# Doubled keys sent right behind their rounding, fewer transfers ahead of the first decay row, kept value halves loaded behind their own stores

## The diff under test

Three things change. ScalarE issues `double_k` directly behind `k_hi` instead of behind the copies of kept value units and the fourth block of turned probabilities. Two of the four loads of head 0's q and k are issued by ScalarE instead of SP, and the load of head 0's v stands behind the decay loads instead of before them. The first two loads of kept value units stand ahead of the loads of four weight blocks instead of behind them and behind the waits on all stores; each load waits for the store of its own unit.

```diff
@@ -397,6 +397,8 @@
             def load_early(n):
 
                 t0, w = TILES[ORDER1[n // U1]]
+                kept = U1 * ORDER1[n // U1] + n % U1
+                sp.wait_ge(s_vst[kept % 2], 16 * (kept // 2) + 16)
                 need(sp, s_g, n - 1)
                 sp.dma_start(vbuf[:, n % 2, 0:w], h_d[n % U1, :, t0:t0 + w]).then_inc(s_vld[n % 2], 16)
 
@@ -419,14 +421,15 @@
                     store_early(early_unit(g)[0])
 
             sp.dma_start(fl, f_d).then_inc(s_f, 16)
-            load_qk(0)
+            for a, src in enumerate((q_d, k_d)):
+                sp.dma_start(raw[0:REST, 0, 4, a, :], src[0, 4 * P:S, :]).then_inc(s_raw[0], 16)
             load_qk(1)
-            load_v(0)
             sp.wait_ge(s_dec, 4)
             sp.dma_start(cum_d, cs).then_inc(s_cum, 16)
             sp.wait_ge(s_cum, 16)
             load_decay(0)
             load_decay(1)
+            load_v(0)
             load_v(1)
             load_qk(2)
             for s in STEPS:
@@ -452,13 +455,11 @@
                 for c in parts_:
                     load_part(c)
 
+            load_early(0)
+            load_early(1)
             loads_for(CUT_FIRST)
             loads_for(CUT_GO[0])
             x_stored(NH)
-            for i in range(2):
-                sp.wait_ge(s_vst[i], 16 * N_EARLY // 2)
-            load_early(0)
-            load_early(1)
             for ti in range(len(ORDER1)):
                 for j in range(U1):
                     n = U1 * ti + j
@@ -597,6 +598,9 @@
 
         @block.scalar
         def _(act):
+            for a, src in enumerate((q_d, k_d)):
+                act.dma_start(raw[:, 0, 0:4, a, :], src[0, 0:4 * P, :].rearrange("(c p) d -> p c d", p=P)
+                              ).then_inc(s_raw[0], 16)
             act.wait_ge(s_dec, 1)
             nc.scalar.activation(lf, fl, ACT.Ln).then_inc(s_dec, 1)
             act.wait_ge(s_const, 5)
@@ -694,11 +698,11 @@
                 pt_hi(s - 1, 1)
                 pt_hi(s - 1, 2)
                 k_hi(s + 1)
+                double_k(s + 1)
                 early(s - 1, 4)
                 early(s - 1, 5)
                 early(s, 0)
                 pt_hi(s - 1, 3)
-                double_k(s + 1)
                 q_hi(s + 1)
                 exps(s, 3)
                 pt_hi(s - 1, 4)
```

## The program it belongs to

```python
def _attn_ref(q, k, v, f):              # (4, 8, 576, 64)
    scores = scale * np.matmul(q, k.transpose(0, 1, 3, 2))
    cum = np.cumsum(np.log(np.clip(f, 0.0001, 1.0)), axis=-1)
    decay = cum[:, :, :, None] - cum[:, :, None, :]
    scores = np.where(causal, -1000000000.0, scores + decay)
    scores = scores - np.max(scores, axis=-1, keepdims=True)
    attn = np.exp(scores)
    attn = attn / (np.sum(attn, axis=-1, keepdims=True) + 1e-09)
    return np.matmul(attn, v)

# x: attention output as (2304, 512); d_ff 1536, then 2048
gate = 1.0 / (1.0 + np.exp(-(x @ w_gate)))
x = (gate * (x @ w_val)) @ w_out
h = x @ w_in
g = np.where(h > 0.0, h, np.exp(np.minimum(h, 0.0)) - 1.0)
return g @ w_out2
```

## The kernel as it stood

| what | value |
|---|---|
| median of 3 runs | 1120.13 us |
| the profiled execution: its time, its span | 1118.46 us, 1116.7 us |
| TensorE (PE) busy | 1060.5 us, 95% of the span |
| VectorE (DVE), ScalarE (ACT), GpSimd (POOL) busy | 522.0, 435.7, 278.7 us |
| mean granted TensorE clock | 0.98 of full speed |
| share of the chain that ended last: PE | 89% |
| the same: all DMA, of it `k<-k` (the doubled keys) | 5%, 4.1% |

### Its profile

How to read it: one execution, slowest core, us unless ns; L and a number is a source line. 1 busy time by engine, 2 the same in 40 slices (tenths; PEclk the granted TensorE clock), 3 DMA queues, 4 the chain that set the end, 5 groups by cost and what they waited for, 6 DMA issues and landing times.

```text
span 1116.7 us, 14749 instructions
## 1 busy us (share of the span) xinstructions
PE 1060.5 (95%) x5392; PEld 904.1 (81%) x5392; DVE 522.0 (47%) x1080; ACT 435.7 (39%) x934; POOL 278.7 (25%) x489
## 2 busy tenths in 40 slices
PE   4777799999999899999999999999999999999998
PEld 3666688888887688888899888888888888888887
DVE  4676777676764353423232243443343343333343
ACT  3666677777876122222222111222222232222232
POOL 3576766766664220200000012100000000000000
PEclk9888899999999899999999999999999999999999
DMA  6566787876874541513211233220020020010010
GB/s 157 151 186 180 194 205 207 240 209 194 227 185 138 167 141 49 168 49 117 72 57 48 67 113 104 66 86 1 1 66 10 1 66 5 1 48 5 1 38 19
DMA packets 126935, 112.79 MB, mean 101 GB/s; under 512 B 64592, under 2 KB 87120, under 8 KB 126864
## 3 DMA queue, kind: packets, MB, share of 16 engines
q1 hardware_dynamic: 124304, 107.14, 33.9%
q10 hardware_dynamic: 2560, 4.72, 1.4%
HBM read 78.72 MB, written 28.39 MB: 96 GB/s over the span
## 4 chain that ended last, share of the span: by engine, by line
PE 89%; DMA 5%; DVE 2%; ACT 1%; issue 1%; SPq 1%; POOL 0%; DVEq 0%; POOLq 0%; ACTq 0%
PE ps L988 19%; PE ps L990 19%; PE ps L989 19%; PE ps L1099 17%; PE ps L983 6%; DMA k<-k 4%; PE ps L964 4%; PE ps L948 3%; PE ps L949 2%; PE ps L926 1%; DVE pt L752 1%; DVE probs L792 1%; ACT pt L644 1%; PE ps L978 0%; DMA decay<-cum_scratch 0%
## 5 line engine op out<-in xcount | busy, mean ns | idle before, releaser
L989 PE MATMUL ps<-acts,wgo 128*128 128x512 f32 (+1 forms) x460 | 169.3, 368 | 0.0
L990 PE MATMUL ps<-acts,wgo 128*128 128x512 f32 (+1 forms) x460 | 169.2, 368 | 0.0
L988 PE MATMUL ps<-acts,wgo 128*128 128x512 f32 (+1 forms) x460 | 169.2, 368 | 0.0
L752 DVE TENSOR_TENSOR hid<-gval,hid 128x512 fp32r<-128x512 f32 (+1 forms) x140 | 90.6, 647 | 90.0 <-ACT hid L739 51.4
L988 PE MATMUL ps<-acts,wv 128*128 128x512 f32 (+1 forms) x340 | 131.8, 388 | 0.0
L1099 PE MATMUL ps<-wgo,hid 128*128 128x512 f32 x540 | 130.8, 390 | 0.0
L990 PE MATMUL ps<-acts,wv 128*128 128x512 f32 (+1 forms) x340 | 125.7, 370 | 0.0
L989 PE MATMUL ps<-acts,wv 128*128 128x512 f32 (+1 forms) x340 | 125.5, 369 | 0.0
L737 ACT ACTIVATE sig<-ps 128x512 f32<-128x512 f32 (+1 forms) x80 | 44.5, 556 | 198.6 <-PE ps L990 198.6
L894 DVE TENSOR_SCALAR sig<-sig 128x512 f32<-128x512 f32 (+1 forms) x80 | 32.1, 401 | 186.3 <-ACT sig L737 186.3
L1099 PEld LDWEIGHTS ps<-wgo,hid 128*128 128x128 f32 x540 | 100.8, 188 | 20.4
(11 more groups left out here) (77 smaller groups left out, 1795.3 us busy)
## 6 DMA issues: line engine op xcount, KB each, us to landing
decay<-cum_scratch SPq DMA_DIRECT2D x64, 288.0 KB, 4.4
xp<-x_scratch SPq DMA_DIRECT2D x48, 256.0 KB, 3.9
x_scratch<-xo SPq DMA_DIRECT2D x64, 144.0 KB, 3.1
val_scratch<-gval SPq DMA_DIRECT2D x36, 256.0 KB, 3.8
vbuf<-val_scratch SPq DMA_DIRECT2D x36, 256.0 KB, 2.6
stage<-in_moe_w_out_dram SPq DMA_DIRECT2D x28, 256.0 KB, 3.6
k<-k ACTq DMA_DIRECT2D x32, 144.0 KB, 3.1
raw<-in_q_dram SPq DMA_DIRECT2D x32, 128.0 KB, 4.4
```

The costliest lines, as they stand in the source:

```text
L752: return nc.vector.tensor_tensor(dst, src, hi_part.bitcast(F32), ALU.subtract)
L988: nc.tensor.matmul(o, w(0), x(0), start=start, stop=False)
L989: nc.tensor.matmul(o, w(0), x(1), start=False, stop=False)
L990: return nc.tensor.matmul(o, w(1), x(0), start=False, stop=stop)
```

## A guess before measuring

The prediction took TensorE, busy 95% of the span, as the bound, with only its gaps to win. It summed 2.2 + 1.8 + 0.2 - 1.3 - 1.0 = 1.9 us, so 1118.2 us, range 1112.5 to 1121.8 us.

## Measured

The edit hardly moved the run time (+0.36%).

The changed kernel takes 1123.27 us (median of 8 runs, 1120.28 to 1125.95), the kernel before 1119.28 us on the same chips (8 runs, 1117.79 to 1121.33). The ratio is 1.0036, 95% interval 1.0020 to 1.0052: some 4 us slower. The profiled execution of the changed kernel is the fastest of its 8, 1120.28 us with a span of 1118.5 us, so its trace holds 1.8 us of the loss (before: span 1116.7 us); the rest has to be found in medians.

A forecast was written before the change was run, and what follows sets the result against it.

The forecast's parts named there:

- Eight heads on the chain give 2.2 us: Heads until about 135 us: issuing the doubled keys right behind the rounding wins 0.3 us of each wait, 2.2 us booked.
- four later ones 1.8 us: Heads with value groups: earlier doubled keys close a gap of 0.48 us in four heads on the chain, 1.8 us won.
- an estimated 0.3 us in some four heads: Heads copying a kept value unit without a key wait: ScalarE's exposed issue delays TensorE's last turn, 1.3 us lost.
- A higher granted clock in the first heads: First heads: the way to a faster result than forecast, no size given; chance of faster 0.34.
- the opening: Start of the kernel: cumulated row stored at 7.02 us though its data were ready at 6.81 us; about 0.2 us won.
- The weights at the change of layers: Change of layers: two kept value loads issue ahead of the weights, lengthening TensorE's wait by about 1.0 us with the shared queue.
- The way to slower that the prediction named: Weights wait 5.2 us for kept values, nine heads lose 3.0 us, against 4.2 us won: 1124.1 us; chance of slower 0.08.

## Afterwards

### Why the prediction was wrong

The main cause of the loss is the doubled keys, the transfer that copies a head's rounded keys to the other partitions, sent right behind their rounding. Put into the old kernel alone, this move took 1121.75 us against 1117.6 us, ratio 1.0044 (1.0028 to 1.0059); with the kept value loads put back in their old place the changed kernel was still at 1.0034 (1.0014 to 1.0053). It cost in two ways. In the first heads, before the value groups begin, TensorE's waits fell, but its products ran longer at a lower granted clock; in the heads with value groups, nine new waits outweighed the key waits saved. The second cause is the kept value loads ahead of the weights: alone 1119.66 us against 1117.6 us, ratio 1.0020 (1.0004 to 1.0037); the profiles of this kernel and of the changed one take 779.3 and 779.6 us from the last head's second block of scores to the end, those of the eight others 776.8 to 778.4 us. The prediction had a sum of 1.9 us faster; measured were 4.0 us slower (1123.27 against 1119.28 us). Step by step:

- **"Eight heads on the chain give 2.2 us", and four later ones 1.8 us.** This is the step that failed: 4.0 us of earlier keys were booked as time won, and none of it came. (By the prediction's own 0.3 and 0.48 us a head the products would be 2.4 and 1.9 us; that changes little.) The issue did move forward by 0.3 and 0.48 us, and TensorE's wait for the keys fell from 20.8 to 7.6 us. In the first heads most of it came back as waits for VectorE, whose work now came later: with the early send there alone, TensorE's last turn of the probabilities waited 1.31 us in the head at 106 us, where it had mostly waited 1.03 us, and the first scores 0.74 us for the row maxima, where they had waited 0.85 to 2.46 us for the key. Over equal work in the first heads, four profiles with the early send have 3.0 us fewer waits in the mean than four with the late one, about what the prediction booked, but 4.1 us more busy time: the same products at a lower clock, for which the sum had no term. The kernel with the early send there alone took 1118.82 us against 1116.83 us (ratio 1.0010, 0.9991 to 1.0028): no win is shown. In the heads with value groups the key wait fell only from 2.6 to 1.4 us, not by 1.8 us.
- **ScalarE's issue costs "an estimated 0.3 us in some four heads", 1.3 us.** The mechanism was right, the number of heads too low. An issue placed behind a copy ran under that copy; right behind the rounding it left ScalarE idle for 0.59 us, and TensorE waited 0.2 us in nine heads, 2.1 us in the changed kernel. With the early send in the heads with value groups alone the trace has the same nine waits (2.2 us), and the kernel took 1118.4 us against 1116.83 us (1.0012, 0.9999 to 1.0024). The prediction priced only four heads without a key wait and let key waits absorb the delay in the others; there was little to absorb it, since only four heads of this stretch had waited for keys at all, 2.6 us together.
- **"A higher granted clock in the first heads" as the way to faster.** It went the other way. The mean granted clock was 0.980 and 0.981 in the kernel before, 0.979 and 0.980 with the kept value loads or the opening alone or the send early only later, and 0.975 to 0.977 in the three experiments with the send early in the first heads and unfilled idle time and in the changed kernel. An estimate of its price: with matmuls added in TensorE's idle time the mean clock rose from 0.980 to 0.996 and the kernel became 9.3 us faster, 0.6 us for each 0.001; a drop by 0.004, as with the early send in the first heads alone, would then cost some 2.3 us, and that kernel's median lost 2.0 us. The clock is not shown to be all of it: with idle time filled and the clock at 1.00 from 31 to 135 us the early send still took 1108.86 against 1107.34 us, with overlapping intervals.
- **The weights at the change of layers arrive "about 1.0 us" later.** Right mechanism, mis-sized by half. The gap grew from 4.33 to 6.54 us, 2.2 us. The two kept value loads took 0.43 and 0.45 us to issue, not 0.33 us, and the first weight block was issued 0.84 us later, which was foreseen as 0.7 us; that it would land in 4.53 instead of 3.33 us, with two 256 KB loads in front of it in the same queue, was put at 0.3 us.
- **The opening "wins about 0.2 us".** Alone it took 1118.12 against 1117.6 us, ratio 1.0011 (0.9993 to 1.0029): too small to tell. The issue of the four loads of head 0's keys and queries ended at 2.4 instead of 3.4 us, but TensorE's wait for them ended at 5.04 us in the changed kernel and at 4.47 and 4.58 us in the two other kernels with this opening, against 4.87 to 4.98 us in the seven without it. The Trainium skill, page "DMA: Bandwidth & Descriptors", section "Issuing engines are not separate DMA queues", says that issuing from several engines only saves the time of the issue; these traces agree, as no more than 0.5 us of the 1.0 us of issue reached TensorE.

Each part's median loss alone (4.2, 2.1 and 0.5 us) adds up to more than the 4.0 us of the whole; each of these numbers has an interval of 1.7 to 2.0 us on either side, which leaves room for that. The way to slower that the prediction named, 1124.1 us from nine heads with a late turn and from weights that wait for the kept values, is close to what was measured, but by luck: it had the nine heads right, overpriced the weights (5.2 us, measured 2.2 us) and still let the key sends win 4.2 us, of which nothing came.

### What to carry to other kernels

Before booking a saved wait, look for what ends next at the same instruction: here 13.2 us of key waits went and 13.9 us of other waits came in the profile. Then look whether the engine still runs at the same clock: in the first heads 3.0 us of waits were saved and 4.1 us of busy time came. A transfer issued right behind the work that it waits for left its engine idle here (0.47 us of issue, 0.59 us of idle time), while an issue behind a running copy cost that engine nothing; so the earliest place for an issue is not the cheapest when that engine feeds the critical one. Loads that nobody needs yet do not belong ahead of loads that the next stage waits for, when both go through one queue.

### What the runs showed of the hardware

The clock had no term in the prediction's sum, and its share turned out large. In the first heads of the kernel before TensorE's granted clock was 0.82 from 31 to 135 us. In the head that begins at 43 us it had idled 1.03 us ahead of its last turn and 1.37 us ahead of the scores; in the others of this stretch it idled 1.03 to 1.22 us and 0.64 to 2.46 us there. The ten products with the values that follow took up to 3.25 us on the chain. With eight matmuls added per head in these two gaps, their results unused, the clock stayed at 1.00, such products took 1.75 to 1.79 us, and the kernel took 1107.34 us instead of 1116.6 us (ratio 0.9917, 0.9895 to 0.9939). The Trainium skill, page "TensorE: Matmul & The Clock Gate", section "What's actually happening", says that TensorE's clock is either 1.2 or 2.4 GHz and is set by how busy the engine has been; the durations, nearly two to one, agree.

Why the early send lowers that clock in the first heads is open: the traces show lower clock (0.79 from 31 to 135 us with the early send there alone, against 0.82) and other waits, but not which of the waits the clock reacted to. It sets in early: in the step of head 1 (from about 24 us on) the same products kept TensorE busy for 10.1 to 10.6 us in all four profiles with the early send, and for 8.1 to 8.2 us in three of the four with the late one (10.3 us in the kernel before). Single profiles scatter, too: the one with the doubled keys alone, the fastest of its runs, had 0.82 from 31 to 135 us.
